# Low parts of queries, keys and outputs computed one step after their high parts, and the values' product one step later

## What was changed

The low parts of queries, keys and outputs on VectorE stand one step after the high parts on ScalarE, and the products with the values stand one step later in TensorE's order. The last block of values of a unit then falls in the first step of the unit after the next, and for the last unit behind the loop. The steps of the transposes of queries and keys move from 2, 5, 0 to 3, 5, 1, and the outputs' high parts from steps 4 and 5 to 5 and 0.

```diff
-    V_AT, X_AT = 1, NQ - 2
-    QK_AT = (2, 5, 0)
+    V_AT, X_AT = 1, NQ - 1
+    QK_AT = (3, 5, 1)
...
                 if u or c:
                     pe.wait_ge(qk_lo, 3 * u + c)
+                if c == 1:
+                    pe.wait_ge(qk_sink, u + 1)
...
-                    if u:
-                        values(u - 1, n)
+                    if gs > NQ:
+                        values(*divmod(gs - NQ - 1, NQ))
...
+            values(u - 1, NQ - 1)
             values(u, 0)
...
-                    if n >= X_AT and u:
-                        act.wait_ge(o_ready, 2 * (u - 1) + n - X_AT + 1)
-                        x_high(u - 1, *X_PARTS[n - X_AT])
+                    if n == X_AT and u:
+                        act.wait_ge(o_ready, 2 * u - 1)
+                        x_high(u - 1, *X_PARTS[0])
+                    if n == 0 and u >= 2:
+                        act.wait_ge(o_ready, 2 * u - 2)
+                        x_high(u - 2, *X_PARTS[1])
...
+            act.wait_ge(o_ready, 2 * u)
+            x_high(u - 1, *X_PARTS[1])
             for n in range(NQ - T_LAG, NQ):
                 probs_high(u, n)
...
-                    if n == QK_AT[2] and u:
+                    if n == QK_AT[2] + 1 and u:
                         qk_low(u, 2)
-                    if n in QK_AT[0:2] and u + 1 < UNITS:
-                        qk_low(u + 1, QK_AT.index(n))
-                        if n == QK_AT[0]:
-                            qk_sinks_low(u + 1)
-                    if n >= X_AT and u:
-                        x_low(u - 1, n - X_AT + 1, *X_PARTS[n - X_AT])
+                    if n == QK_AT[0] + 1 and u + 1 < UNITS:
+                        qk_low(u + 1, 0)
+                    if n == 0 and u:
+                        qk_low(u, 1)
+                    if n == 0 and u >= 2:
+                        x_low(u - 2, 1, *X_PARTS[0])
+                    if n == 1 and u >= 2:
+                        x_low(u - 2, 2, *X_PARTS[1])
+                    if n == QK_AT[0] + 1 and u + 1 < UNITS:
+                        qk_sinks_low(u + 1)
...
+            x_low(u - 1, 1, *X_PARTS[0])
             sum_of(u, NQ - 1)
             scale_of(u, NQ - 1)
+            x_low(u - 1, 2, *X_PARTS[1])
```

## The program it belongs to

```python
B, H, S, D = 2, 8, 768, 64                     # n_sink = 4, window = 128
scores = (q @ k.T) / sqrt(D)
keep = (key < 4) | ((query - key >= 0) & (query - key < 128))
a = softmax(where(keep, scores, -1e9))         # denominator + 1e-9
x = (a @ v) as [B*S, H*D]                      # 1536 x 512
h = x @ w_in                                   # 512 x 2048
g = (a0 + a1*h + a2*h**2 + a3*h**3) / (1 + |b0|*|h| + |b1|*h**2 + 1e-6)
x = g @ w_out                                  # 2048 x 512
h = x @ w_in2
out = (h * sigmoid(1.702*h)) @ w_out2
```

## Baseline

| what | value |
|---|---|
| median of 3 runs | 699.91 us (697.18 to 701.01) |
| profiled execution | 700.66 us |
| its span, first to last instruction | 698.5 us |
| TensorE matmuls busy | 666.5 us, 95% |
| VectorE busy | 408.5 us, 58% |
| ScalarE busy | 367.8 us, 53% |
| GpSimd busy | 155.3 us, 22% |
| mean granted TensorE clock | 0.976 |

### Profiler output for the unedited kernel

The page is one execution under the profiler, slowest core; times in us unless marked ns, Lnnn a source line. Parts: engine busy times, 40 slices in busy tenths (PEclk is TensorE's granted clock), DMA queues, the critical chain, the costliest instruction groups (busy, mean ns, idle before and its releaser), DMA issues.

```text
span 698.5 us, 9393 instructions
## 1 busy us (share of the span) xinstructions
PE 666.5 (95%) x3240; PEld 548.0 (78%) x3240; DVE 408.5 (58%) x860; ACT 367.8 (53%) x732; POOL 155.3 (22%) x246
## 2 busy tenths in 40 slices
PE   4887888999999999999999999999999999999998
PEld 3776777888888887888878888888888888878886
DVE  5766666667888889888898886222222222232222
ACT  3767776568888766666688887211111211111112
POOL 5446464344544100000024444200000000000000
PEclk9999999789999999999999999999999999999999
DMA  5633333202222100000013332000001000010001
GB/s 118 174 73 69 69 69 69 84 2 90 91 92 91 61 0 1 1 0 1 0 31 100 110 93 91 1 1 0 1 8 54 1 0 1 0 61 1 0 1 60
DMA packets 64046, 30.88 MB, mean 44 GB/s; under 512 B 41856, under 2 KB 58240, under 8 KB 64000
## 3 DMA queue, kind: packets, MB, share of 16 engines
q1 hardware_dynamic: 63184, 30.10, 15.3%
q10 hardware_dynamic: 816, 0.20, 0.1%
HBM read 26.61 MB, written 3.15 MB: 43 GB/s over the span
## 4 chain that ended last, share of the span: by engine, by line
PE 80%; ACT 9%; DVE 7%; issue 3%; ACTq 1%; DMA 1%; DVEq 0%
PE bank L443 26%; PE bank L445 25%; PE bank L444 25%; ACT probs L676 3%; DVE probs L845 2%; ACT PT L663 1%; PE bank L454 1%; ACT qk_t L644 1%; PE bank L492 1%; DVE qk_t L811 1%; PE bank L493 1%; DVE X L970 1%; ACTq L221 1%; DMA out_dram<-den 1%; PE bank L500 0%
## 5 line engine op out<-in xcount | busy, mean ns | idle before, releaser
L443 PE MATMUL bank<-X,W 128*128 128x512 f32 x384 | 151.0, 393 | 0.0
L445 PE MATMUL bank<-X,W 128*128 128x512 f32 x384 | 150.7, 393 | 0.0
L444 PE MATMUL bank<-X,W 128*128 128x512 f32 x384 | 149.9, 390 | 0.0
L944 DVE TENSOR_TENSOR bank<-vm,bank 128x512 f32<-128x512 f32 x48 | 33.4, 696 | 185.7 <-ACT vm L755 185.7
L755 ACT ACTIVATE vm<-bank 128x512 f32<-128x512 f32 x48 | 28.9, 601 | 204.1 <-PE bank L445 204.1
L386 POOL TENSOR_TENSOR W<-stage,W 128x512 fp32r<-128x512 f32 x64 | 81.7, 1296 | 211.6 <-ACT W L638 211.6
L444 PEld LDWEIGHTS bank<-X,W 128*128 128x128 f32 x384 | 72.1, 188 | 16.6
L445 PEld LDWEIGHTS bank<-X,W 128*128 128x128 f32 x384 | 72.1, 188 | 16.6
L443 PEld LDWEIGHTS bank<-X,W 128*128 128x128 f32 x384 | 72.1, 188 | 16.0
L443 PE MATMUL bank<-G,W 128*128 128x512 f32 x192 | 76.0, 396 | 2.0 <-DVE G L908 1.1
L443 PE MATMUL bank<-W,G 128*128 128x512 f32 x192 | 76.1, 396 | 1.1 <-DVE den L952 1.1
(11 more groups left out here) (103 smaller groups left out, 1232.2 us busy)
## 6 DMA issues: line engine op xcount, KB each, us to landing
stage<-in_moe_w_in_dram SPq DMA_DIRECT2D x32, 256.0 KB, 2.7
stage<-in_moe_w_out_dram SPq DMA_DIRECT2D x32, 256.0 KB, 3.0
q_nat<-in_q_dram SPq DMA_DIRECT2D x48, 64.0 KB, 2.2
k_nat<-in_k_dram SPq DMA_DIRECT2D x48, 64.0 KB, 2.2
v_nat<-in_v_dram SPq DMA_DIRECT2D x16, 192.0 KB, 3.1
out_dram<-h SPq DMA_DIRECT2D x5, 256.0 KB, 2.0
out_dram<-den SPq DMA_DIRECT2D x5, 256.0 KB, 2.2
v_ex<-v_sp SPq DMA_DIRECT2D x4, 128.0 KB, 2.4
```

The costliest lines, as they stand in the source:

```text
L443: pe.matmul(o, wh, mh, start=start, stop=False, skip_group_check=skip)
L444: pe.matmul(o, wh, ml, start=False, stop=False, skip_group_check=skip)
L445: return pe.matmul(o, wl, mh, start=False, stop=stop, skip_group_check=skip)
L944: ve.tensor_tensor(gate_bank[f % 2][:, :], vm[:, f % 2, :], h_bank[f % 2][:, :], ALU.mult).then_inc(g_ready, 1)
```

## Forecast, written ahead of the run

The prediction took a ring of waits through VectorE and ScalarE to bound attention, with TensorE next, leaving 17 us; two thirds, 11 us, less 1 us for tail and new waits gave 700 - 10 = 690 us, range 681 to 699 us.

## Measured

Run time went down by 3.5%.

The changed kernel took 674.41 us (674.28 to 674.86, 4 runs) against 698.54 us before (697.01 to 701.01, 4 runs): the ratio is 0.9652, with a 95% interval of 0.9618 to 0.9687.

What follows compares the result with a forecast made beforehand.

Steps and rivals of the forecast that it cites:

- The ring through VectorE: Attention: VectorE's next row minimum stands behind a low part waiting for ScalarE's high part; most of 37 us of waits goes.
- the 11 us of the forecast: Attention stage: expected gain, two thirds of the 17 us to be had on TensorE, before 1 us of costs.
- The ceiling: Attention, 22 to 148 us: TensorE is busy 109 of 126 us, so at its clock there only 17 us can be won.
- could move either way: Attention stretches: granted clock 0.78 to 0.99, which fewer gaps could raise or lower; it sets much of the range's width.
- one wait of 5.9 us: Attention: values one step later free TensorE of its 5.9 us wait for the sinks' low part, ahead of the sink values.
- The rival way, slower by new stalls: Attention: two transposes stall TensorE 1.5 us each per unit, 21 us against 17 us of gaps filled; 704 us; slower 0.07.
- The tail: End of attention: one more block of values, about 1 us; 1 us was taken off for tail and new waits.

## Afterwards

### Why the prediction was wrong in size, and what made the gain

The time fell by 24 us, from 698.5 to 674.4 us, where 10 us were forecast, to 690 us with a range of 681 to 699 us.

**The main cause.** The gain has two halves. The first is the new order of TensorE's work, the values one step later together with the first transpose of queries and keys at step 3 in place of 2; with it the granted clock stays full. With this order and every low part in the step of its high part the kernel took 685.3 us (ratio 0.979), 13.8 us less than the kernel before beside it. The second is the late low parts on VectorE, the remaining 10.9 us: the outputs' 5.7 us (685.3 to 679.6 us) and the queries' and keys' 5.2 us (679.6 to 674.4 us). The 674.4 us are of another series of runs; by the ratios to the kernel before, the second half is 9.9 us. Time for a unit of attention went from 17.63 to 15.79 to 14.26 us, and seven units hold 23.6 us of the difference.

**The ring through VectorE was right.** The prediction said that VectorE's next row minimum stands behind a low part that waits for ScalarE's high part, and that of 37 us of such waits only a part would be won. The trace of the kernel before shows such a turn (start and duration in us, then the instruction; `probs` on ScalarE are exponentials, `PT` and `qk_t` high parts, and on VectorE `qk_t` is the low part and `probs` the row minimum):

```profile
81.01 0.58 ACT probs L676 x3
81.58 0.48 ACT PT L663
82.06 0.50 ACT qk_t L644
82.56 0.02 issue
82.58 0.06 DVE qk_t L811
82.65 0.55 issue
83.19 0.42 DVE probs L845
```

The waits from 22 to 162 us went from 37.3 to 2.0 us, and putting the low parts back cost 10.9 us. That this is near the 11 us of the forecast is chance: those were two thirds of TensorE's idle time, for the whole change. In the old order, with the transposes at steps 3, 5, 1, the kernel took 705.3 us with the low parts of queries and keys in the step of their high parts and 696.5 us with them late: 8.8 us, or 7.4 us by the ratios, a part of it through a higher clock. Against the kernel before, whose transposes stand at 2, 5, 0, that is only 2.6 us. Late low parts at the steps 2, 5, 0 were not run, nor the outputs' alone in the old order.

**The ceiling was wrong; this is the step that failed.** The prediction took TensorE's idle time in the stage, 126 - 109 = 17 us, as all that was to be had "at the clock it has there", and forecast two thirds of it. The idle time did that: over seven units it fell from 15.3 to 3.3 us, by 12.0 us, where 11 us were forecast. But the busy time, which the sum held fixed, fell as well, from 108.1 to 96.5 us, by 11.6 us with the same matmuls, and together that is 23.6 us, above the ceiling. The busy time fell in two steps. With the new order alone it was 101.8 us: 6.3 us less, while the clock of these units went from 0.89 to 1.00. With the late low parts it fell by another 5.3 us at a clock of 1.00 on both sides; there it had held pauses between matmuls that are too short to show as idle, since a record of 0.27 to 0.28 us covers a matmul that the next can follow after 0.11 us. That explanation is read from the records and their ends are modelled; the 5.3 us are measured. The prediction named the clock as something that "could move either way" and gave it no term.

**What the clock was worth.** Eleven useless matmuls in a unit, put into the gaps of the kernel before, made it faster, 693.4 us against 699.1 us, at a mean clock of 0.992 to 0.997 in place of 0.973 to 0.990. The kernel's own runs say the same: those of the 48 executions of it beside the experiments that had a clock of 0.973 took 701.5 to 701.8 us, those at 0.990 took 695.4 to 696.7 us. A line through all 48 gives 693 us at full clock, an estimate by extrapolation. So of the 24 us about 6 are the clock, an estimate from these runs, and the 6.3 us by which TensorE's busy time fell with the order agree with it. The other 8 us or so of the first half go with idle time that closed and were not split further.

**The order of TensorE was counted as a small thing.** The prediction gave the later values one wait of 5.9 us and a cost of 1 us in the tail. Taking that one wait away by itself, by letting the products behind it read other data, gave 698.4 us against 699.9 us, within the noise of no change: TensorE's wait at the third transpose took its place, growing from 6.1 to 12.6 us over 98 us. Neither half of the order does much alone. The values later with the transposes where they were took 695.3 us (ratio 0.995). The transposes moved with the values where they were took 705.3 us (ratio 1.006), slower, at clocks down to 0.964. Both took 685.3 us. Of the three transposes it is the first that counts: with it at step 3 and the third back at step 0 the kernel took 683.5 us, with it at step 2 and the third at step 1 it took 693.3 us. So the first is worth 8 us with the third at step 1 and 12 us with the third at step 0. The third's own effect, 683.5 against 685.3 us, is not resolved: the intervals of the two ratios overlap.

**Why the first transpose counts** is read from two chains and not isolated. With it at step 2, its low parts on VectorE end just ahead of step 3's row minimum; the low part of the probabilities follows; TensorE waits for that, and then has transposes and the twelve matmuls of the cut block of values to do before the scores that VectorE needs. From 69.91 us, the row minimum, to 74.04 us, the one that TensorE's scores release, the chain takes 4.1 us. With it at step 3, the same late release comes one step on, where the block of values has six matmuls, and the chain from 60 to 92 us does not go through TensorE. A run that shortens only that block was not made.

**The rival way, slower by new stalls, did not come.** The prediction priced two transposes that follow their low part by one step at 1.5 us each in a unit, 21 us. It overlooked a third: the first transpose at step 3 also needs a low part of step 2. In the changed kernel the waits for low parts at all three hold 1.0 us from 22 to 162 us, with 0.2 us the longest. That a long wait need not cost is seen in the fastest kernel without late low parts (683.5 us): TensorE waited 6.9 us at its transposes, off the chain.

**The tail** was priced at 1 us. From the last unit's first copy to the end it is 553.2 us after and 554.9 us before, so the moved block of values cost nothing that can be seen.

**Where it stands now.** The chain of waits in attention has ScalarE no more: it is VectorE's row minimum and low parts, then TensorE's transposes, values and scores. From 58 to 76 us TensorE is busy 17.5 us of 18, VectorE 16.2 and ScalarE 16.0. In such a stretch little is left to win by order alone.

### What to carry to other kernels

Before taking TensorE's busy time as a floor, look at the granted clock of the same stretch: busy time at a low clock shrinks when the gaps close, so the ceiling on the gain is idle time plus what the clock gives back. Even at full clock busy time held pauses too short to show: 5.3 us of 101.8 us here. Where several engines work in a ring, one wait taken away only lengthens the next; price the whole order of a step, each engine's place in it, and try two moves together when each alone does little. Ask of every wait whether it is on the chain: here waits of 6.9 us in all cost nothing that could be seen, and one transpose with its low part placed a step earlier cost 8 to 12 us.

### What the hardware showed that was not expected

The granted clock fell to its lower level after short gaps. In the kernel before, TensorE was busy 1.71 us of 3 us with no idle time over 0.80 us, and in the next 3 us the mean clock was 0.61; matmuls of 128 columns then started 0.21 us apart in place of 0.11 us. The Trainium skill, TensorE: Matmul & The Clock Gate, "A second HAM failure mode: psum-queue depth-cycling", says that in another kernel frequent micro-idles between groups of matmuls made the clock go to and fro between two levels; the trace agrees, with mean clocks of 1.00, 0.61 and again 1.00 in stretches of 3 us between 72 and 84 us. In the table of the section "Why this matters for your kernels" of the same page, the Trainium skill asks to avoid idle gaps far longer than those seen here; gaps of 0.49 and 0.80 us went ahead of this fall, and the measurement decides. The fall did not follow every time: from 54 to 57 us TensorE was busy 1.71 us of 3 us too, and the clock stayed at 1.00. That the gaps cost clock is shown by filling them with useless matmuls, which took the mean clock of the run from 0.973 to 0.990 up to 0.992 to 0.997.

The mean clock of one and the same kernel varied from run to run, 0.973 to 0.990 before and 0.964 to 0.983 with only the transposes moved, and the times with it, over 7.4 us (695.4 to 702.8 us) and 11.6 us (696.0 to 707.6 us). The kernels whose clock stayed at 0.997 or more varied by 0.1 to 2.5 us. TensorE's busy time is not a measure of its work alone: at a clock of 1.00 the same 793 matmuls of seven units were busy for 101.8 us with the low parts early and 96.5 us with them late.
